# A gated scan and two expert layers: constants beside the scan, a fourth search round, search ends through PE, and the first weight work between placing products

### What does this kernel compute?

```python
h = f[:, t] * h + i[:, t] * x[:, t]          # for each t; f from sigmoid(f_logit), i = 1 - f
# first expert layer: N = 20224 tokens, E = 8 experts, cap = N // E = 2528
logits = x @ w_gate
for idx in np.argsort(-logits.flatten()):    # best (token, expert) pair first
    tok, e = idx // E, idx % E
    if assigned[tok] >= 0 or counts[e] >= cap: continue
    assigned[tok] = e; counts[e] += 1
out[mask_e] = np.maximum(x[mask_e] @ w1[e], 0) @ w2[e]
# second layer: expert = argmax(x @ w_gate2), output scaled by its softmax weight
```

### What does the change do?

Seven things are changed.

1. The block of constants is gone. POOL makes its tiles at the head of its part of the scan, the identity first with a semaphore of its own, and DVE makes its tiles at the head of its part. PE and ACT wait for the identity only.
2. `TRIED` is 4 instead of 3. A round beside the blocks has three steps instead of four: `filled` and `next_round` of round r-1 go into the step of the first half of round r, ahead of it. `TRY` moves from step 18 to 19.
3. The first search's ends come from `best` (160 columns) and not from all scores, over partitions by a PE transpose, a DVE maximum and a PE product (`all_ends`, `one_row`) in place of POOL's reduction. The minimum of all scores, for later searches, is found in round 0.
4. A placing group has 20 columns instead of 16, so there are 8 groups.
5. In the first routing ACT's `split_high` and `keep_w2` and PE's `turn_w2` go between the last four groups. The first gate products go to another PSUM bank and do not wait for `rows_known`.
6. DVE's zero and set-up tiles, before ahead of the search, come behind the first expert's `split_low`; the last split piece comes behind `ready`.
7. SP stores the zero row at its end instead of at its start. Beside the blocks the gate products and the low splits are one step earlier or spread otherwise (`GATED`, `LOWS`).

```diff
-TRIED = 3
+TRIED = 4
-TRY = FIRST_ROUND + 4 * TRIED
+TRY = FIRST_ROUND + 3 * TRIED + 1
-GATED = 35
-LOWS = {33: (0, 1), 34: (2,), 35: (3, 4), 36: (5, 6), 37: (7,), 38: (8,)}
+GATED = 34
+LOWS = {32: (0,), 33: (1,), 34: (2, 3), 35: (4, 5), 36: (6,), 37: (7,), 38: (8,)}
-    GROUP = 16
+    GROUP = 20
@@ scan_stage
+            pe.wait_ge(made.ident_made, 2)
+            act.wait_ge(made.ident_made, 2)
+            constants_pool(pool, c, made)
+            constants_dve(dve, c, made)
@@ sync
-            sp.wait_ge(zero_ready, 1)
-            sp.dma_start(dst[E * N:E * N + 1, :], zero[:]).then_inc(zero_stored, 16)
             for k in range(E):
...
             load(w1_next, w2_next, 0, E)
+            sp.wait_ge(zero_ready, 1)
+            sp.dma_start(dst[E * N:E * N + 1, :], zero[:]).then_inc(zero_stored, 16)
@@ gpsimd
-            pool.wait_ge(ends_ready, 2)
-            pool.partition_all_reduce(endg[:], ends[:], P, bass.bass_isa.ReduceOp.max).then_inc(ends_all, 1)
@@ tensor
+            def all_ends(q, cols):
+                pe.wait_ge(ends_ready, q + 1)
+                pe.transpose(turnedP[0:cols, :], ends[:, 2 * q:2 * q + cols], c.ident[:]).then_inc(ends_turned, 1)
+                pe.wait_ge(ends_row, q + 1)
+                pe.matmul(endP[:, 0:cols], c.ones[0:cols, :], end_diag[0:cols, 0:cols],
+                          start=True, stop=True).then_inc(ends_all, 1)
@@ tensor, first routing
+            all_ends(0, 2)
             for r in range(TRIED):
...
+                if r == 0:
+                    all_ends(1, 1)
...
             for g in range(GROUPS):
                 products(0, g)
-            for q in range(FC * DH // TPC):
-                turn_w2(0, q)
+                if g >= GROUPS - 4:
+                    turn_w2(0, g - GROUPS + 4)
@@ scalar, first routing
             for g in range(GROUPS):
                 place_part(0, g)
-            for q in range(4):
-                split_high(0, 2 * q)
-                split_high(0, 2 * q + 1)
-                keep_w2(0, q)
-            split_high(0, SPLITS - 1)
+                if g >= GROUPS - 4:
+                    split_high(0, 2 * (g - GROUPS + 4))
+                    split_high(0, 2 * (g - GROUPS + 4) + 1)
+                    keep_w2(0, g - GROUPS + 4)
             act.wait_ge(ready, 1)
             act.activation(ex[:, 0, 0:1], s[:, 0, 0:1], ACT.Exp).then_inc(exps, 1)
+            split_high(0, SPLITS - 1)
@@ vector, beside the blocks
-                    elif FIRST_ROUND <= n < FIRST_ROUND + 4 * TRIED:
-                        r, part = divmod(n - FIRST_ROUND, 4)
-                        if part < 2:
+                    elif FIRST_ROUND <= n <= FIRST_ROUND + 3 * TRIED:
+                        r, part = divmod(n - FIRST_ROUND, 3)
+                        if part == 0 and r > 0:
+                            filled(k, r - 1)
+                            next_round(r - 1)
+                        if part < 2 and r < TRIED:
                             above_half(k, r, part)
                         elif part == 2:
                             spread_counts(k, r)
-                        else:
-                            filled(k, r)
-                            next_round(r)
@@ vector, first routing
+            ph.do(dve.memset(c.score[:, :, NT:NG], 0.0))
+            best_score()
+            ph.do(dve.tensor_reduce(ends[:, 0:1], best[:, 0:NT], AX.X, ALU.max))
+            ph.do(dve.tensor_reduce(tmp[:, 0:1], best[:, 0:NT], AX.X, ALU.min))
+            dve.tensor_scalar(ends[:, 1:2], tmp[:, 0:1], -1.0, None, ALU.mult).then_inc(ends_ready, 1)
+            mark_best()
+            one_row(0, 2)
+            rank_best()
+            choose()
...
+                if r == 0:
+                    ph.do(dve.tensor_reduce(tmp[:, 2:3], c.score[:, :, 0:NT], AX.XY, ALU.min))
+                    dve.tensor_scalar(ends[:, 2:3], tmp[:, 2:3], -1.0, None, ALU.mult).then_inc(ends_ready, 1)
                 spread_counts(0, r)
+                if r == 0:
+                    one_row(1, 1)
                 filled(0, r)
                 next_round(r)
+                if r == 0:
+                    dve.wait_ge(ends_all, 2)
+                    ph.do(dve.tensor_scalar(lo0[:], endP[:, 0:1], -1.0, None, ALU.mult))
+                    ph.do(dve.memset(home[:], 0.0))
+                    ph.do(dve.memset(ordered[:], 0.0))
+                    ph.do(dve.tensor_copy(grid_col[:], c.colf[:]))
...
             finish(0)
-            for n in range(SPLITS):
+            for n in range(SPLITS - 1):
                 split_low(0, n)
+            dve.memset(zero[:], 0).then_inc(zero_ready, 1)
+            st.do(dve.memset(s[:], 0.0))
+            for b in range(2):
+                st.do(dve.memset(rows[b][:], 0.0))
+            dve.sem_inc(hl_ready, 2)
+            st.do(dve.memset(c.rows_f[:, NG:COLS2], 0.0))
+            st.do(dve.memset(c.rows_s[:, 0:TPC], 0.0))
+            st.do(dve.memset(c.rows_i[:, NG:COLS2], 0))
...
             dve.sem_inc(ready, 1)
+            split_low(0, SPLITS - 1)
```

More of the change, by code:

```diff
@@ L98, in bc_n @@
     return ap.unsqueeze(2).to_broadcast([P, E, n])
[L101 to L143, removed]
-            st.do(dve.tensor_scalar(kj[:, 0:1], ki[:], E - 1, None, ALU.bitwise_and))
-            st.do(dve.tensor_scalar(kj[:, 1:2], ki[:], E.bit_length() - 1, None, ALU.arith_shift_right))
-            st.do(dve.tensor_copy(kf[:], kj[:]))
-            st.do(dve.tensor_scalar(rm[:, 0, :], rm[:, 0, :], E - 1, None, ALU.bitwise_and))
-            st.do(dve.tensor_copy(rf[:, 0, :], rm[:, 0, :]))
-            st.do(dve.tensor_copy(rf[:, 1, 0:T * Q], rm[:, 1, 0:T * Q]))
-            st.do(dve.tensor_scalar(c.dsel[:], c.rowf[:, 0:E], kf[:, 0:1], None, ALU.is_equal))
-            st.do(dve.tensor_scalar(c.sel[:], rf[0:E * Q, 0, :], kf[0:E * Q, 1:2], None, ALU.is_equal))
-            st.do(dve.tensor_scalar(c.esel[:], c.rowf[0:E * Q, 0:E], kf[0:E * Q, 1:2], None, ALU.is_equal))
-            st.do(dve.tensor_scalar(c.diag[:], rf[0:E * Q, 1, 0:T * Q], kf[0:E * Q, 0:1], None, ALU.is_equal))
-            st.do(dve.memset(c.ones_b[:], 1.0))
-            for n in range(ROUNDS):
-                st.do(dve.memset(c.shrink[:, n:n + 1], float((T + 1.0) ** -(n + 1))))
@@ L518, in route_and_experts @@
         home = sb("home", [P, NG], BF16)
-        ends = sb("ends", [P, 2])
+        ends = sb("ends", [P, 3])
+        end_row = sb("end_row", [2, 1])
+        end_diag = sb("end_diag", [2, 2])
         endg = sb("endg", [P, 2])
@@ L680, in route_and_experts, with piece @@
         block = ctx.enter_context(nc.Block())
-        def piece(b, n):
+        def piece(k, n):
+            b = k % 2
             if n < UP_SPLITS:
@@ L837, in through_gate @@
                     pe.wait_ge(gate_in, 16)
-                if q == 0:
+                if q == 0 and k > 0:
                     pe.wait_ge(rows_known, k + 1)
@@ L958, in split_high @@
             def split_high(k, n):
-                raw, high, low = piece(k % 2, n)
+                raw, high, low = piece(k, n)
                 if n < UP_SPLITS:
@@ L1369, in _ @@
-            dve.tensor_scalar(ends[:, 1:2], tmp[:, 0:1], -1.0, None, ALU.mult).then_inc(ends_ready, 1)
-            ph.do(dve.memset(c.score[:, :, NT:NG], 0.0))
-            ph.do(dve.memset(home[:], 0.0))
             ph.do(dve.memset(left[:], float(CAP)))
             ph.do(dve.memset(closed[:], 0.0))
-            ph.do(dve.memset(ordered[:], 0.0))
-            best_score()
-            mark_best()
-            rank_best()
-            choose()
-            dve.memset(zero[:], 0).then_inc(zero_ready, 1)
@@ L1381, in _ @@
[L1381 to L1388 removed]
             dve.wait_ge(ends_all, 1)
[L1391 removed]
+            ph.do(dve.tensor_copy(endg[:], endP))
```

104 lines of the change are left out of this document (79 added, 25 removed).

### What does the profiler show before the change?

One profiled execution on the slowest core, in us unless ns is written; L12 is line 12 of the kernel. 1 busy time (PEld: TensorE's weight loads), 2 busy tenths in 40 slices (PEclk: granted clock), 3 DMA queues, 4 the chain that ended last, 5 costly groups with the idle time before them and its releaser, 6 DMA issues. The chain is left out here.

```text
span 2484.7 us, 51948 instructions
## 1 busy us (share of the span) xinstructions
PE 2280.2 (92%) x18014; PEld 2124.1 (85%) x18015; DVE 1391.4 (56%) x3427; ACT 824.7 (33%) x2043; POOL 910.3 (37%) x1037
## 2 busy tenths in 40 slices
PE   6884599949999999999999949999999999999997
PEld 5773488838888888888888849999999999999997
DVE  5887667667676766677754433333343333433333
ACT  3441224204242332424333313333333333333332
POOL 3441123303333323323332325355353534435333
PEclk9996599969999999999999979999999999999999
DMA  6992102102121211112212112122121211211111
GB/s 228 335 341 97 52 27 69 43 9 69 39 74 43 69 35 58 59 39 69 73 48 68 51 60 76 42 75 79 45 74 42 78 49 41 76 46 45 40 42 39
DMA packets 86192, 182.96 MB, mean 74 GB/s; under 512 B 14318, under 2 KB 50929, under 8 KB 86066
## 3 DMA queue, kind: packets, MB, share of 16 engines
q0 software_dynamic: 31872, 85.58, 11.1%
q1 hardware_dynamic: 33330, 75.00, 8.9%
q10 hardware_dynamic: 20864, 20.71, 2.6%
HBM read 118.94 MB, written 64.13 MB: 74 GB/s over the span
## 5 line engine op out<-in xcount | busy, mean ns | idle before, releaser
L1716 DVE SCALAR_TENSOR_TENSOR m_hl<-m_hP,m_hh 128x256 fp32r<-128x256 f32 x664 | 281.9, 425 | 517.1 <-ACT m_hh L1675 517.1
L1675 ACT ACTIVATE m_hh<-m_hP 128x256 fp32r<-128x256 f32 x664 | 254.6, 383 | 501.1 <-PE m_hP L1626 500.4
L987 ACT ACTIVATE m_hh<-m_hP 128x512 fp32r<-128x512 f32 x320 | 191.3, 598 | 665.6 <-PE m_hP L862 663.9
L737 POOL DMA_INDIRECT y_rows<-m_rows,m_dest x164 | 182.9, 1115 | 581.6 <-DVE m_dest L1308 532.7
L1268 DVE SCALAR_TENSOR_TENSOR m_hl<-m_hP,m_hh 128x512 fp32r<-128x512 f32 x320 | 220.7, 690 | 312.7 <-ACT m_hh L987 309.5
L1564 POOL DMA_INDIRECT m_xg<-y_rows,m_idx x170 | 168.6, 992 | 100.9 <-POOL m_idx L1560 71.2
L727 POOL DMA_INDIRECT m_xg<-h_rows,m_idx x164 | 173.5, 1058 | 56.4 <-issue 37.5
L1575 POOL DMA_INDIRECT out_dram<-m_rows,m_dest x166 | 167.7, 1010 | 51.4 <-issue 50.0
L1560 POOL COPY m_idx<-rows_i 128x2 int32 (+1 forms) x85 | 15.6, 184 | 402.9 <-ACT m_meta L1679 360.3
L1637 PE MATMUL m_yP<-w_1h,m_hh 128*128 128x256 f32 x672 | 138.4, 287 | 0.0
L1637 PE MATMUL m_yP<-w_0h,m_hh 128*128 128x256 f32 x656 | 135.9, 289 | 0.0
(11 more groups left out here) (312 smaller groups left out, 5703.5 us busy)
## 6 DMA issues: line engine op xcount, KB each, us to landing
w_raw<-in_moe_w_dram SPq DMA_DIRECT2D x32, 1024.0 KB, 6.1
f_in<-in_f_logit_dram SPq DMA_DIRECT2D x39, 512.0 KB, 5.2
x_in<-in_x_dram SPq DMA_DIRECT2D x39, 512.0 KB, 6.5
h_rows<-rows ACTq DMA_DIRECT2D x39, 512.0 KB, 6.0
m_xg<-y_rows,m_idx POOLq DMA_INDIRECT x170
out_dram<-m_rows,m_dest POOLq DMA_INDIRECT x166, 2.5
m_xg<-h_rows,m_idx POOLq DMA_INDIRECT x164
y_rows<-m_rows,m_dest POOLq DMA_INDIRECT x164, 2.6
```

The costliest lines, as they stand in the source:

```text
L737: pool.indirect_dma_start(dst[:, :], bass.IndirectOffsetOnAxis(ap=dest[:, k:k + 1].bitcast(U32), axis=0), rows[(i - 1) % 2][:, k, 0:ROW].b ...
L987: act.activation(hh[f % 2][:], hP[f % 2][:], ACT.Relu).then_inc(hh_ready, 1)
L1675: act.activation(hh[f % AHEAD][:], hP[f % AHEAD], ACT.Relu).then_inc(hh_ready, 1)
L1716: dve.scalar_tensor_tensor(out=hl[f % AHEAD][:], in0=hP[f % AHEAD], scalar=0.0, in1=hh[f % AHEAD][:].bitcast(F32), op0=ALU.max, op1=ALU.su ...
```

### How long did it take before?

| | |
|---|---|
| three executions | 2484.31, 2484.69 (median), 2486.61 us |
| profiled execution | 2486.45 us, span 2484.7 us |
| PE busy | 2280.2 us, 92% |
| DVE busy | 1391.4 us, 56% |
| ACT, POOL busy | 824.7 us, 910.3 us |
| mean granted TensorE clock | 0.961 of full |

### What did the forecast say?

Read by stage, DMA loads bound the scan, a DVE chain the stretch behind it, PE the blocks. Terms -10.8 - 5.6 + 9.3 - 1.0 - 50.1 + 33.6 - 2 = -26.6 gave 2459 us, range 2440 to 2478.

### Faster or slower?

Run time went down by 1.2%.

| | kernel before | changed kernel |
|---|---|---|
| median | 2485.38 us (2484.31 to 2486.61) | 2455.84 us (2455.32 to 2456.58) |
| ratio | | 0.9876, 95% interval 0.9864 to 0.9888 |
| profiled execution, span | 2484.7 us | 2453.5 us |

What follows compares the result with a forecast made beforehand.

Steps and rivals of the forecast that it cites:

- Constants beside the scan: Start: first load issued at 0.8 instead of 11.64 us, -10.8 us; DVE's 0.9 us lateness swallowed by a wait for POOL.
- Ends: Before the first comparison: cheaper reductions and moved tiles cut DVE's 16.8 us to 11.2, -5.6 us.
- Fourth round and round 0: First search: +7.5 us for one more round and 1.8 for added work in round 0, together +9.3.
- Loop of ACT and PE: Placing's last four groups: weight work makes 3.0 us a group instead of 1.95; whole placing and weight stage -1.0 us.
- Memsets beside the gathers: Before the first block: DVE's fast modes and POOL exclude each other from a shared port, so POOL's DMAs could wait.
- A search beside the blocks: Six searches: 2.3 us of PE work and 3.3 of waits each for the fourth, three-step rounds, +33.6 us.
- The exact path: `exact_if_over` branch beside the blocks, taken once before: the fourth round avoids it, -50.1 us; rival that it stays, chance 0.09.
- Groups beside the blocks: Seven experts: two fewer groups each, about 0.15 us of PE's change-over apiece, -2 us.
- The rest of the program: Parts without a term of their own, such as the second layer: forecast to change by 0.
- The clock rival: Beside the blocks: new PE waits of 1.2 and 1.5 us lower PE's clock, +52 us, so 2511; chance 0.02.

Runs made afterwards that it cites:

- e2: Changed kernel with the constants in a block of their own ahead of the scan again: 2467.16 us, ratio 0.9924.
- e3: Changed kernel with the high splits, copies and transposes of w2 behind all eight placing groups again: 2454.58 us, ratio 0.9877.
- e5: Changed kernel, four rounds laid out so that no comparison is late, search ending one step later: 2458.77 us, ratio 0.9889.
- e1: Kernel before with only the change's four three-step rounds, 20-column groups, gate products and low splits; head left as it was: 2481.98 us, ratio 0.9986.
- e4: Changed kernel with three rounds instead of four, still three steps each: 2440.07 us, ratio 0.9816.
- e6: e4 with the first range's lower end taken from all scores again instead of the best scores: 2496.66 us, ratio 1.0037.
- e10: Kernel before with the margin above the highest score 2^-9 instead of 2^-10, no instruction changed: 2537.26 us, ratio 1.021.
- e12: e7 with the margin above the highest score 2^-9 instead of 2^-10: 2516.29 us, ratio 1.0123.
- e8: Changed kernel plus POOL's old reduction over partitions, into a tile nothing reads, at its old place: 2465.72 us, ratio 0.9912.
- e9: e7 with a fourth round, also in four steps, so a search ends three steps later than in the changed kernel: 2496.91 us, ratio 1.0048.
- e7: Changed kernel with three rounds in four steps each, and the weight work behind the groups as in e3: 2418.4 us, ratio 0.9719.

### Why was the prediction right, and where not?

The total is nearer than its parts. In spans the change brought 31.2 us for 26.6: 6.0 that nobody expected in the second layer and 0.7 ahead of the first routing, against 2.0 that the six experts fell short and 1.2 behind them. Without the second layer the forecast would have been about 3 us low instead of 3 high, so that it lies this near is in part luck.

- **Constants beside the scan**: right. 11.3 us by e2's median and 11.4 by the fourteen profiles for 10.8 worked out, with the 0.9 us of lateness swallowed as the rows said.
- **Ends**: right, 11.08 us for 11.2. **Fourth round and round 0**: right, +9.2 for +9.3.
- **Loop of ACT and PE**: right in mechanism and size, 3.04 us a turn for 3.0, `found` 19.95 us behind the first group for 19.8, and e3 shows that the loop is a loss of 1.85 us. "What is late next is DVE's set-up" holds: the gathers were in at 283.6, 3 us ahead of ACT's cast that waits for `ready`.
- **Memsets beside the gathers**: no danger here. The four gathers' issues took 1.32, 1.28, 1.48 and 0.94 us. The first two and the start of the third lay beside DVE's low splits; the fourth, beside the first large memset, took no longer than later ones with little beside them (0.94 to 0.97).
- **A search beside the blocks**: the sum right, 5.7 us for 5.6 if the smaller groups gave nothing, the parts less so. The waits are 1.10, 0, 1.46 and 0.19 for 1.2, 0.1, 1.5 and 0.5. What is left, 3.0, was put at 2.3 for PE's part: the rows' own durations (0.75, 0.75 and 0.48) and 0.1 for each neighbour. No row shows where the other 0.7 lies. The waits were priced as a loss that comes on top of the work; e5 took them away and the time did not fall.
- **The exact path**: the amount right (50 us), the cause only half of it. I wrote that the fourth round takes it away, and e1 shows that it does, with the old ends. But e4 shows it gone with three rounds, and e6 shows it back with the old lower end. The prediction read "the first search's ends" as work to be priced, and not as numbers that every later search inherits. The new lower end and the fourth round are each sufficient for this input, so the term of -50.1 would have come with either one alone. It was named as a risk that new grids could catch a search, with a chance of 0.09 in all; with three rounds that risk is large, as e10 and e12 show, and with four none was seen in 14 searches.
- **Groups beside the blocks**: wrong, small. -2 was forecast; the seventh expert, which has groups and no search, took 131.5 us for 131.0, and the six with a search fell 2.0 us short of -18.2.
- **The rest of the program**: left at zero, and the second layer moved by 6 us. 5.1 of them are the head of it, which goes with POOL's program by e8. That alone is more than the miss of 3 us in the median.
- **The clock rival**: right to doubt it here (the clock stays 1.00 beside the blocks with waits of 1.1 to 1.5 us), and its mechanism is real: in e9, behind a wait of 3.9 us, the granted clock fell to a mean of 0.67, and in e4 already behind two waits of 2.2 and 2.4 us. The Trainium skill (TensorE: Matmul & The Clock Gate, "HAM oscillation — how this bites in real kernels") says that waits for data between bursts put the array back to half rate; e9's windows, with a wait for a gather, agree.

### What carries over to other kernels?

When a kernel has a branch that depends on data, count how often it was taken in the trace before explaining a change by it, and ask of each edited constant or range what later decisions inherit from it; one changed margin moved this kernel by 51 us and e7 by 98, with no instruction changed. A median on one input is then not a property of the kernel: vary a harmless number to see the spread. Ahead of removing a wait, ask what the engine that is waited for does instead, since in e5 13.5 us of waits only changed their name. A result of one pair of profiles is worth a look at all the others: e2's stage of interest read 7.7 us where fourteen profiles say 11.4.

### What did the runs show of the hardware?

- POOL stood 6.7 to 7.1 us at one place, for nothing that the profile shows, in kernels whose POOL program has one reduction more, 1200 us earlier. The stretch from gather to store at the head of that stage took 29.6 to 30.4 us with it and 24.9 to 26.5 without. The cause is open.
- PE stood up to 5.8 us at a product behind a branch (e4) with nothing named, 5.0 in e6, 3.65 once in e7 and 3.2 in e12.
- The granted clock held at 1.00 through waits of 1.1 to 1.5 us. Of five waits of 2.2 to 2.4 us in e4, with PE busy back to back ahead of them, it fell behind two. It fell behind the 3.65 of e7, the 5.78 of e4 and all six of 3.9 to 4.0 in e9.
- The scan, with its DMA engines at a share of 0.91 to 1.01 in windows of three profiles, took 182.4 to 185.8 us in profiles of kernels that run it alike.
